# Reordering the first loads and the first Gram products of a fused delta-rule attention and MoE kernel

## The edit

The first keys and the first queries are loaded apart (first_piece, x = 0 and x = 1), one transfer for each half of the batch, the keys first; TensorE forms key-key products when the keys are there and key-query products after them. The second keys and queries are issued before phi, w_out and w3, half of them on ScalarE's queue behind beta. The first values are split: chunks 0 and 1 go ahead of w1 and w2, chunks 2 and 3 behind them, each half with its own semaphore. The Gram products of the second iteration stand ahead of the products that form P. GpSimd masks the key-query products of the first iteration in one operation in place of VectorE's two, and the 47 small products on TensorE at the start are gone. Of the three products that TensorE does on zeros before solve_rows, the first now waits for a link near the end of solve_first.

```diff
-def landed(k):
+def landed(k, half):
-    return 80 * (k + 1)
+    return (16, 64)[half] * (k + 1)
...
+        def first_piece(r, x):
+            return (KQ[0][64 * r:64 * r + D, :, :, x].rearrange("p y h t -> p (y h) t"),
+                    kq[0, r].rearrange("d (h x t) -> d h x t", h=2 * H, x=2)[:, :, x])
...
@@ SyncE
-                sp.dma_start(dst[:, :, 0:half], src[:, :, 0:half]).then_inc(kv_in[p], 16)
-                for b in range(B):
-                    sp.dma_start(dst[quad(quarter(half, b)), :, half:], src[quad(b), :, half:]).then_inc(kv_in[p], 16)
+                if 0 in halves:
+                    sp.dma_start(dst[:, :, 0:half], src[:, :, 0:half]).then_inc(kv_in[p][0], 16)
+                if 1 in halves:
+                    for b in range(B):
+                        sp.dma_start(dst[quad(quarter(half, b)), :, half:],
+                                     src[quad(b), :, half:]).then_inc(kv_in[p][1], 16)
...
+            for x in range(2):
+                sp.dma_start(*first_piece(0, x)).then_inc(kq_first[x], 16)
             for i in range(H // 2):
-                sp.dma_start(*kq_piece(0, 0, i, 0)).then_inc(kq_first[i], 16)
+                sp.dma_start(*kq_piece(1, 1, i, 0)).then_inc(kq_in[1][0], 16)
             sp.dma_start(phi_sb[:], phi.rearrange("(c p) f -> p c f", p=128)).then_inc(phi_in, 16)
             sp.dma_start(wot_raw, wot.rearrange("(c p) f -> p c f", p=128)).then_inc(wot_in, 16)
             load_w3t(0)
             load_w3t(1)
-            reload_kq(1, 1)
-            load_kv(0, 0)
+            kv_pieces(0, 0, (0,))
             sp.dma_start(w_raw[0], w1.rearrange("(c p) f -> p c f", p=128)).then_inc(w12_in[0], 16)
             sp.dma_start(w_raw[1], w2.rearrange("(c p) f -> p c f", p=128)).then_inc(w12_in[1], 16)
+            kv_pieces(0, 0, (1,))
             sp.wait_ge(part_ps, 2)
-            load_kv(1, 1)
+            kv_pieces(1, 1)
...
@@ GpSimd
+            pool.wait_ge(mask_in, 1)
+            pool.wait_ge(pt_raw, STEPS)
+            m = PT[0][:].rearrange("p s h i -> p (s h) i")
+            nc.gpsimd.tensor_tensor(m, m, upper[:].unsqueeze(1).broadcast_to([128, STEPS * H, C]),
+                                    ALU.mult).then_inc(pt_mask, STEPS)
...
-                    pool.wait_ge(kv_in[p], landed(k))
+                    for half in range(2):
+                        if s1 > 2 * half:
+                            pool.wait_ge(kv_in[p][half], landed(k, half))
...
@@ ScalarE
-            for i in range(H // 2):
-                act.dma_start(*kq_piece(0, 0, i, 1)).then_inc(kq_first[i], 16)
+            for x in range(2):
+                act.dma_start(*first_piece(1, x)).then_inc(kq_first[x], 16)
             (beta, eight transfers)
+            for i in range(H // 2):
+                act.dma_start(*kq_piece(1, 1, i, 1)).then_inc(kq_in[1][1], 16)
...
             for i in range(STEPS):
-                act.wait_ge(gs_done, i + 1)
+                act.wait_ge(q_gram, i // 2 + 1)
                 pt_copy(0, i)
+            for i in range(STEPS):
+                gram_out(1, i, first_gram[1][i])
+                pt_copy(1, i)
...
-            for r in range(2):
-                key_merge(1, r)
             part_out(2, 128)
             part_out(3, 128)
             act.wait_ge(p_ps, 1)
             (copy of P)
-            for i in range(STEPS):
-                gram_out(1, i, first_gram[1][i])
-                pt_copy(1, i)
+            for r in range(2):
+                key_merge(1, r)
             w_high(0)
...
@@ VectorE
-                    dve.wait_ge(kv_in[0], landed(0))
+                    dve.wait_ge(kv_in[0][0], landed(0, 0))
...
-                        first_pt(0, 0, 1)
                         set_up(1, q, k)
...
-                    if g == 1:
-                        first_pt(0, 1, STEPS)
...
@@ TensorE
-                if s == 0:
-                    pe.wait_ge(kv_in[p], landed(k))
+                if s % 2 == 0:
+                    pe.wait_ge(kv_in[p][s // 2], landed(k, s // 2))
...
-                    pe.wait_ge(pt_mask, 1 if g == 0 else (g // STEPS + 1) * STEPS)
+                    pe.wait_ge(pt_mask, (g // STEPS + 1) * STEPS)
...
-            pe.wait_ge(consts, 1)
-            for i in range(FILLERS):
-                q = slice(32 * (i % 4), 32 * (i % 4) + 32)
-                mm(pY[q, 0:32], ident[q, q], ident[q, q], start=True, stop=True)
+            def first_grams(x, pair, sem_, by):
+                for h in range(H):
+                    for j, s in enumerate(GRAM_ORDER[2 * pair:2 * pair + 2]):
+                        for b in range(B):
+                            r, c = 64 * (b % 2), h * 64 + C * x
+                            last = mm(first_gram[0][2 * pair + j][quad(quarter(s, b)), c:c + C],
+                                      KQ[0][r:r + D, b // 2, h, 0, C * s:C * s + C],
+                                      KQ[0][r:r + D, b // 2, h, x, C * s:C * s + C], start=True, stop=True)
+                last.then_inc(sem_, by)
+            pe.wait_ge(kq_first[0], 32)
             apart(pe, pe_passed)
-            for i in range(H // 2):
-                pe.wait_ge(kq_first[i], 32)
-                for pair in range(2):
-                    gram_products(0, pair, first_gram[0][2 * pair:2 * pair + 2], 2 * i, 2 * i + 2)
+            for pair in range(2):
+                first_grams(0, pair, gram_done, 2)
+            pe.wait_ge(kq_first[1], 32)
+            for pair in range(2):
+                pe.wait_ge(gs_done, 2 * pair + 2)
+                apart(pe, pe_passed)
+                first_grams(1, pair, q_gram, 1)
+            (the block below moved here)
+            pe.wait_ge(gs_done, STEPS)
+            pe.wait_ge(pt_raw, STEPS)
+            for r in range(2):
+                pe.wait_ge(kq_in[1][r], keys_landed(1, 0))
+            apart(pe, pe_passed)
+            for pair in range(2):
+                gram_products(1, pair, first_gram[1][2 * pair:2 * pair + 2])
...
             add_parts(pY, 128, p_ps)
-            (the block above stood here)
             pe.wait_ge(p_done, 1)
-            for sem_, i in ((r_done, 1), (x_link, 1), (x_link, 2)):
+            for sem_, i in ((prep_link, prep_base(1) - 4), (r_done, 1), (x_link, 1)):
                 pe.wait_ge(sem_, i)
                 mm(pK[:], ident[:], Macc[:, 0:HF], start=True, stop=True)
```

More of the change, by code:

```diff
@@ L33 @@
 T_W3, T_WO = 7, 10
-FILLERS = 47
 ROOT_LINKS, ROOT_SPLIT = 14, 5
@@ L230, in delta_moe_kernel @@
         kq_in = [[sem(f"kq_in{p}{r}") for r in range(2)] for p in range(2)]
-        kq_first = [sem(f"kq_first{i}") for i in range(H // 2)]
-        kv_in = [sem("kv_in0"), sem("kv_in1")]
+        kq_first = [sem(f"kq_first{x}") for x in range(2)]
+        kv_in = [[sem(f"kv_in{p}{half}") for half in range(2)] for p in range(2)]
         beta_in, phi_in, wot_in = sem("beta_in"), sem("phi_in"), sem("wot_in")
@@ L238, in delta_moe_kernel @@
         wp_ps, wp_done, p_ps, p_done = (sem(x) for x in ("wp_ps", "wp_done", "p_ps", "p_done"))
-        pt_raw = sem("pt_raw")
+        q_gram, pt_raw = sem("q_gram"), sem("pt_raw")
         km_done = sem("km_done")
@@ L342, in _, with kv_pieces @@
         def _(sp):
-            def kv_pieces(n, p):
+            def kv_pieces(n, p, halves=(0, 1)):
                 src = kv[n].rearrange("p (a s f) -> p a s f", a=2, s=STEPS)
@@ L347, in kv_pieces @@
                 half = STEPS // 2
-                sp.dma_start(dst[:, :, 0:half], src[:, :, 0:half]).then_inc(kv_in[p], 16)
-                for b in range(B):
-                    sp.dma_start(dst[quad(quarter(half, b)), :, half:], src[quad(b), :, half:]).then_inc(kv_in[p], 16)
-            def load_kv(n, p):
-                kv_pieces(n, p)
+                if 0 in halves:
[4 more added lines that the diff above has]
+                                     src[quad(b), :, half:]).then_inc(kv_in[p][1], 16)
             def load_w3t(i):
@@ L534, in key_merge @@
                 if n == 0:
-                    for i in range(H // 2):
-                        act.wait_ge(kq_first[i], 32)
+                    for x in range(2):
+                        act.wait_ge(kq_first[x], 32)
                 elif s == 0:
@@ L1270, in slot_sum @@
                     last.then_inc(m_ps, 1)
-            pe.wait_ge(consts, 1)
-            for i in range(FILLERS):
-                q = slice(32 * (i % 4), 32 * (i % 4) + 32)
-                mm(pY[q, 0:32], ident[q, q], ident[q, q], start=True, stop=True)
-            apart(pe, pe_passed)
-            for i in range(H // 2):
-                pe.wait_ge(kq_first[i], 32)
-                for pair in range(2):
-                    gram_products(0, pair, first_gram[0][2 * pair:2 * pair + 2], 2 * i, 2 * i + 2)
+            def first_grams(x, pair, sem_, by):
[8 more added lines that the diff above has]
+            pe.wait_ge(kq_first[0], 32)
+            apart(pe, pe_passed)
+            for pair in range(2):
[12 more added lines that the diff above has]
```

(1 more changed line is left out.)

## The computation

```python
k_n = k / (np.linalg.norm(k, axis=-1, keepdims=True) + 1e-06)
for t in range(S):                                   # S = 768, D = 48
    kt, vt, bt = (k_n[:, :, t], v[:, :, t], beta[:, :, t, None])
    y[:, :, t] = np.einsum('bhd,bhde->bhe', q[:, :, t], state)
    v_old = np.einsum('bhde,bhd->bhe', state, kt)
    state = state + bt[:, :, :, None] * np.einsum('bhd,bhe->bhde', kt, vt - v_old)
x = y.transpose(0, 2, 1, 3).reshape(3072, 384)
h = ((x @ w1) * (x @ w2)) @ w3                       # w1, w2: 384 x 1024, w3: 1024 x 1024
x = h @ w_out                                        # w_out: 1024 x 384
logits = x @ phi                                     # 32 slots, 8 experts
d = softmax over the tokens; slot_input = d.T @ x
slot_out[e] = max(slot_input[e] @ w1[e], 0) @ w2[e]
out = (softmax over the slots of logits) @ slot_out
```

## Where the time went without the edit

| What | Value |
|---|---|
| time, median of 3 runs | 489.81 us |
| the profiled execution's own span | 491.4 us |
| TensorE matmul busy | 447.6 us, 91% |
| VectorE, ScalarE, GpSimd busy | 236.5, 226.6, 184.6 us |
| TensorE busy from 0 to 5, 5 to 13.5, 13.5 to 22, 22 to 37.5, 37.5 to 49.3 us | 1.50, 4.41, 4.53, 9.83, 4.15 us |
| TensorE busy from 49.3 to 54.4, 54.4 to 62.3, 62.3 to 75, 75 to 100 us | 5.10, 6.02, 12.70, 25.00 us |
| granted clock in 22 to 37.5, 37.5 to 49.3, 49.3 to 54.4, 54.4 to 62.3 us | 0.77, 0.50, 0.53, 1.00 |
| DMA rate from 5 to 13.5, 13.5 to 22, 22 to 37.5, 37.5 to 49.3, 49.3 to 54.4, 54.4 to 62.3 us | 254, 385, 250, 282, 320, 64 GB/s |
| start of the first Gram products, by piece of the first keys and queries | 5.06, 9.54, 11.22, 12.64 us |

### Profiler output for the unedited kernel

How to read it: one execution, slowest core, us unless ns; L and a number is a source line. 1 busy time by engine, 2 the same in 40 slices (tenths; PEclk the granted TensorE clock), 3 DMA queues, 4 the chain that set the end, 5 groups by cost and what they waited for, 6 DMA issues and landing times.

```text
span 491.4 us, 21398 instructions
## 1 busy us (share of the span) xinstructions
PE 447.6 (91%) x9729; PEld 322.7 (66%) x9729; DVE 236.5 (48%) x499; ACT 226.6 (46%) x408; POOL 184.6 (38%) x329
## 2 busy tenths in 40 slices
PE   4663899999999999999999999999999999999972
PEld 3322367777877878787776877777877777744442
DVE  3898667444643547344384425653362431244123
ACT  1321646555646455655464554556545454224112
POOL 1001399831388602887018880168820000000000
PEclk9975799999999999999999999999999999999997
DMA  7999601440005500065000640000170094799939
GB/s 196 384 220 280 179 5 43 95 129 3 4 7 127 131 5 4 3 131 131 4 4 3 128 127 12 3 5 3 49 298 3 23 366 132 265 418 425 419 155 372
DMA packets 21002, 64.96 MB, mean 132 GB/s; under 512 B 2352, under 2 KB 3760, under 8 KB 20016
## 3 DMA queue, kind: packets, MB, share of 16 engines
q1 hardware_dynamic: 20208, 62.71, 40.1%
q10 hardware_dynamic: 704, 0.89, 0.7%
HBM read 58.87 MB, written 4.72 MB: 129 GB/s over the span
## 4 chain that ended last, share of the span: by engine, by line
PE 82%; DMA 7%; SPq 4%; issue 3%; DVE 2%; ACT 1%; DVEq 0%
PE pB L1208 20%; PE pA L1208 20%; PE pKY L1110 5%; PE pKY L1159 4%; PE pD L1144 4%; PE pKY L1125 4%; DMA step_slab<-e_dram 4%; DMA arena<-kq_dram 3%; PE pT L1240 3%; PE pG L1240 3%; PE pD L1248 2%; PE pT L1094 2%; SPq L363 2%; PE pT L1171 2%; SPq L356 1%
## 5 line engine op out<-in xcount | busy, mean ns | idle before, releaser
L750 DVE TENSOR_TENSOR arena<-a_sb,pB 128x512 f32<-128x512 f32 x41 | 28.2, 688 | 138.9 <-PE pB L1208 136.0
L490 POOL TENSOR_TENSOR prod_p<-prep_slab 128x30 f32<-128x30 f32 (+9 forms) x150 | 75.5, 504 | 47.0 <-DVE prep_slab L819 36.1
L491 POOL TENSOR_TENSOR prep_slab<-prep_slab,prod_p 128x30 f32<-128x30 f32 (+9 forms) x150 | 82.6, 551 | 11.8
L1208 PE MATMUL pB<-whi,xhi 128*128 128x512 f32 x135 | 55.6, 412 | 0.0
L1208 PE MATMUL pB<-whi,xlo 128*128 128x512 f32 x135 | 53.3, 395 | 0.0
L1208 PE MATMUL pB<-wlo,xhi 128*128 128x512 f32 x135 | 53.1, 393 | 0.0
L529 ACT ACTIVATE step_slab<-pKY 32x384 f32<-32x384 f32 x92 | 44.3, 481 | 15.2 <-PE pKY L1159 13.3
L1208 PE MATMUL pA<-whi,xhi 128*128 128x512 f32 x135 | 50.5, 428 | 0.0
L1208 PE MATMUL pA<-wlo,xhi 128*128 128x512 f32 x135 | 46.6, 398 | 0.0
L1208 PE MATMUL pA<-whi,xlo 128*128 128x512 f32 x135 | 46.6, 397 | 0.0
L557 ACT ACTIVATE a_sb<-pA 128x512 f32<-128x512 f32 x47 | 28.1, 598 | 19.7 <-PE pA L1208 18.9
(11 more groups left out here) (284 smaller groups left out, 877.5 us busy)
## 6 DMA issues: line engine op xcount, KB each, us to landing
arena<-e_dram SPq DMA_DIRECT2D x7, 1536.0 KB, 15.4
arena<-kq_dram SPq DMA_DIRECT2D x44, 192.0 KB, 5.8
late_w<-e_dram SPq DMA_DIRECT2D x4, 1536.0 KB, 10.9
arena<-kv_dram SPq DMA_DIRECT2D x6, 768.0 KB, 5.5
arena<-kv_dram SPq DMA_DIRECT2D x24, 192.0 KB, 6.0
arena<-w3t_dram SPq DMA_DIRECT2D x2, 2048.0 KB, 20.0
arena<-w_dram SPq DMA_DIRECT2D x1, 4096.0 KB, 13.8
out_dram<-late_w SPq DMA_DIRECT2D x6, 576.0 KB, 5.4
```

What stands on the lines that cost most here:

```text
L490: link(nc.gpsimd.tensor_tensor(pv, a, x, ALU.mult))
L491: link(nc.gpsimd.tensor_tensor(dst, dst, pv, ALU.add))
L750: nc.vector.tensor_tensor(ab_tile(s, p)[:, half * HF:(half + 1) * HF], a_sb[:], up_bank(t, half, 1), ALU.mult).then_inc(ab_done, 1)
L1208: last = mm(up_bank(t, half, w), lhs[:, c * 128:(c + 1) * 128], rhs[:, w, c, fc], start=(k == 0), stop=(k == 3 * KC - 1))
```

## Forecast, written ahead of the run

The start was taken as bound by VectorE's chain to TM and TensorE 4.73 us behind it. Gains of 4.7 + 4 + 1 = 9.7 us, less 2 us for Z, left 7.5 to 8 us: 482.2 us, range 478.5 to 487.5 us.

## Measured

New time over old: 1.047, so slower.

The changed kernel took 513.65 us (median of four runs, 510.5 to 515.74) against 489.88 us before: a ratio of 1.047, with a 95% interval of 1.0432 to 1.0507. It is 23.8 us slower; 482.2 us were predicted. The profiled execution spans 514.0 us against 491.4 us.

What follows compares the result with a forecast made beforehand.

Steps and rivals of the forecast that it cites:

- What bounds the start: First 60 us: the first solve_rows, at 54.39 us, sets the end; VectorE's and TensorE's chains lead there; the rest passes on.
- the stop of 7.59 us: Middle of TensorE's second Gram products before: a halt without visible wait; its return would not undo the 4.73 us gain.
- the 4.73 us: TensorE's lag behind TM before solve_rows: removed by second Gram products some 20 us earlier and zero products starting earlier.
- My strongest way to slower: Start: late w1 costs 3 us and TensorE's stop returns behind 45 us, 7.6 us, against 9.7 us: about 491 us.
- VectorE's start, 4 us earlier: VectorE's start on the Gram products: at about 9.5 us in place of 13.50 us, since keys alone are half the bytes.
- The 1 us for the values: VectorE's wait for values before TM: chunks 0 and 1 no longer behind the second keys, 1 us gained.
- ScalarE's split of w1 ahead of Z: ScalarE after solve_rows: w1 lands near 44 to 46 us, its 2.8 us split ends 2 us after Z could be copied.
- The mask on GpSimd: First iteration's mask, ahead of TM: with the set-up of the second iteration, leaves VectorE no later than before.

## Looking back

### Why the prediction was wrong

**The cause.** The changed kernel is slower because TensorE waits for its own program, above all at the start: in the profiled executions 16.05 of the 22.6 us are lost ahead of the first state_step and 6.6 us behind it. The program comes in pieces of 16 KB, one for every 128 matmul records (two records to a product), on a DMA queue beside the loads. The change puts 256 narrow first Gram products (128 before) and, right behind them, the 128 second ones into the stretch where the DMA queues are full. TensorE halts five times, for 4.1 to 8.2 us: 27.5 us in all by 47.2 us. The first solve_rows starts 13.2 us later. The products so bring the larger part, some 15 of the 23.8 us; the new loads bring the rest (last paragraph of this section). Three runs show that the stops are waits for the program and cost time. Adding only 81 small products to the kernel before, under 3 us of work, made it 12.5 us slower. Taking only the 128 extra products out of the changed kernel, with both loads then awaited, brought it from 513.65 to 504.87 us. With every load behind the first keys and queries held back, and the same products, the stop ahead of the second pair of key products fell from 8.21 to 3.31 us.

**What bounds the start: right for before, wrong for after.** I took the start to be bound by VectorE's substitution, which ends with the triangular matrix TM, and by TensorE behind it, and the rest to pass on what comes. The first holds in the trace before. After, solve_rows came 10.7 us after TM: the path is the Gram products, then the matrix P (phi, w_out and w3 in one), on TensorE with ScalarE's copies between. The three zero products, which I let start before the substitution ends, stood behind P as well and began at 64.82 us. The rest did not only pass on what comes: it added 6.6 us of its own.

**The step that failed: the stop of 7.59 us.** I had seen TensorE halt in the middle of the second Gram products without a wait, called it unexplained, and wrote that moving the products earlier removes the 4.73 us by which TensorE came after TM, "also if the same stop comes back earlier". It came after TM by 10.7 us instead. The stop has a cause that moves with the work: one for every 128 records, wherever they are issued faster than pieces arrive. The kernel before has such cuts too. From 13.85 to 40.3 us it issued 254 records, two pieces, over 26.5 us: 76 of the wide products that form P, spread out by waits for w_out and w3, then 178 of the second Gram products. Only the end of the second piece showed, and it is the stop of 7.59 us. The change took that cover away, and made 512 records of the 256 of the first products. My strongest way to slower counted one returned stop, not five.

**VectorE's start, 4 us earlier: of the wrong sign.** The keys were used at 9.01 us, and VectorE took the first pair of key products at 10.70 us, 2.8 us earlier than before. It took the second pair at 20.38 us, since the piece of program that holds its last products came behind the keys. Before, the same operation stood here:

```profile
14.38 0.58 DVE L765 TENSOR_TENSOR prep_slab<-pB,upto 128x256 f32<-128x256 f32 x1
```

So the second pair came 6.0 us later. With 2.2 us for the mask (below), and 1.04 us saved on the values, this is the 7.2 us by which TM came later, at 56.9 us; I had put it at 44.7 us. Putting back the 47 small products gave the second pair at 16.05 us.

**The 1 us for the values: right, without effect on the time.** VectorE no longer waited for them, and P came after TM all the same.

**ScalarE's split of w1 ahead of Z: near in size, for another reason.** Z is the result of solve_rows. Its copy started at 69.71 us, 1.2 us after the end of solve_rows, where I had put 2 us. w1 landed at 43.8 us, near my 44 to 46 us, and didn't set this: the split ran from 67.04 us since ScalarE's copy of P, ahead of it, came only at 64.38 us. That the size came near is luck.

**The mask on GpSimd: not free.** I said that the mask leaves VectorE no later than before. VectorE's timeline of the changed kernel, beside the mask of 2.35 us that GpSimd starts at 34.99 us:

```profile
34.59 0.38 DVE L842 TENSOR_TENSOR prod_p<-prep_slab 128x210 f32<-128x210 f32 x1
35.01 2.57 DVE L843 TENSOR_TENSOR prep_slab<-prep_slab,prod_p 128x210 f32<-128x210 f32 x1
```

The second operation is of the size of the first and took 2.57 us in place of 0.38 us: 2.2 us on the way to TM, hidden here behind P. In the kernel before it took 0.38 us. With the 47 small products put back, the mask came at 32.29 us, and another of these additions, which started at 32.32 us, took 2.56 us. The Trainium skill, "SBUF — State Buffer", section "Who interferes with whom", says that a VectorE instruction with two inputs in SBUF contends with a GpSimd instruction that reads SBUF, and that the later one blocks; this row agrees.

**The later 6.6 us: unforeseen.** TensorE's waits without a releaser between 100 and 400 us are 7.9 us after and 1.3 us before. The cuts of the program fall elsewhere:

| Kernel | Matmul records | Remainder by 128 | Waits without a releaser, 100 to 400 us | First state_step to the end |
|---|---|---|---|---|
| before | 9729 | 1 | 1.3 us | 430.0 us |
| changed, with 47 small products back | 9985 | 1 | 2.2 us | 430.2 us |
| new loads, TensorE's program as before | 9729 | 1 | 2.7 us | 430.7 us |
| before with 81 more small products | 9891 | 35 | 5.7 us | 433.0 us |
| changed | 9891 | 35 | 7.9 us | 436.6 us |
| changed, first Gram products 64 wide | 9635 | 35 | 7.6 us | 435.7 us |
| changed, second Gram products behind P | 9891 | 35 | 6.4 us | 435.7 us |
| changed, weight loads held | 9891 | 35 | 4.3 us | 432.5 us |
| changed, all later loads held | 9891 | 35 | 4.7 us | 433.9 us |

The three whose cuts fall as before keep 430 to 431 us, the six others lose 2.5 to 6.6 us, and the waits are longest where the loss is largest. Each row is one execution, and the timed runs of the kernel before lie as much as 6 us apart (488.0 to 494.06 us), so a difference of 3 us in a single row is not safe. The split in two groups, and the 6.4 us between the changed kernel with and without the 47 small products, carry the reading that the cuts matter. Full DMA queues are not what makes most of these later stops. For three of the four longest in the changed kernel (1.18, 1.11 and 0.95 us; the longest is 1.76 us), the only packet that moved in the stop and the 2 us before it was one instruction packet. What sets the size within the six is open.

**The shares.** With the new loads, the GpSimd mask and the earlier zero products, but TensorE's products as before, the kernel took 500.03 us, 8.5 us above before. The products can only start at 14.74 us, and then wait 7.09 us for a piece of program; state_step starts 7.9 us later than before. The remaining 15 us or so of the 23.8 us come with the products (narrow, first in line, without the small ones ahead). By the profiled executions, 8.2 us of these lie ahead of the first state_step and 5.9 us behind it. Within the 8.5 us, the late joint arrival of keys and queries was not told apart from the packet size.

### What to carry to other kernels

Count instructions, not only busy time, where many small matmuls meet full DMA queues. Here 128 matmul records with their weight loads used a 16 KB piece of program in 1.5 us, and the next was there 3.6 to 3.9 us after the one before it with idle queues, and 6.2 to 7.5 us with full ones. Such stops show in the timeline as "issue" at equal counts of records, with an "instruction" packet in each. Don't split a product in two there to start half of it sooner: the split cost about 9 us here. Wide, slow products between the small ones gave cover in the kernel before; putting only these back ahead of the second Gram products brought 3.4 us, with overlapping intervals. A stop that the profile doesn't explain is to be explained before work is moved across it.

### What was unexpected of the hardware

- Where small products followed each other closely, TensorE stopped first after 223 matmul records and then every 127 or 128, with and without the 47 small products, and even when only two program packets moved in 7.5 us (stops of 2.06 and 2.33 us).
- 81 more small products, under 3 us of work, cost 12.5 us.
- The place of the program's cuts goes with a later stretch of 430.0 to 430.7 us or of 432.5 to 436.6 us; three of the four longest stops in it came with nothing but an instruction packet moving.
- One VectorE addition took 2.57 us in place of 0.38 us beside a GpSimd multiply.
